# Turning half of the attention units' probabilities by VectorE and DMA in place of TensorE

### Which function is being tuned?

```python
# attention: B, H, S, D = 4, 8, 576, 64; heads 0-3 see 32 keys back, heads 4-7 see 32 keys back in steps of 4
attn = softmax(where(mask, q @ k.T / 8, -1e9)) @ v
x = attn.transpose(0, 2, 1, 3).reshape(4, 576, 512)
# first mixer
theta = x @ w_theta                                   # 512 x 512
y = w_tok_r @ (x * cos(theta)) + w_tok_i @ (x * sin(theta))   # 576 x 576 each
u = x + y
x = u + relu(u @ w_ch)
# second mixer
h = relu(x @ w_in); u, v = h[..., :512], h[..., 512:]
v = w_spatial @ layernorm(v) + b_spatial
out = (u * v) @ w_out
```

### What was edited?

From unit 12 on, TensorE no longer turns the probabilities. VectorE turns 32x32 blocks of them (`turn_blocks`) into a buffer, ScalarE issues a DMA of that buffer to DRAM (`send_blocks`), and SyncE issues three DMAs that bring the blocks back in turned order (`fetch_probs`); the value matmuls wait for these. Units from 12 on are turned at step t+2, fetched at step t+3 and multiplied at step t+4 as before; in batches 1 and 2 the turns of the three units from `at + 2` on are put among the tiles of the next batch. Odd units from 15 on score into banks 2 and 3. The last unit's values go to bank 0. Step 16 moves from behind the last mix block of batch 0 to its front. From the last value on, the ring of PSUM banks has the three old banks from the oldest and then 1, 2, 3, 4, 0. The split of u of batch 0's first part comes before the last rotate and split.

```diff
+FAR_TURN_LAG, FETCH_LAG = 2, 3
+FAR = 12
+KB, QB = TK // 32, P // 32
+BLOCK = NJ * 32
...
         def scores_at(i):
+            if i % 2 and i >= FAR + 3:
+                return TURNED
...
+        def values_at(t):
+            return SCORES if t == NU - 1 else VALUES
...
+        def turns_due(i, hold):
+            if hold:
+                return flow("turn", min(i - TURN_LAG + 1, FAR))
+            return flow("turn", i - (FAR_TURN_LAG if i - FAR_TURN_LAG >= FAR else TURN_LAG) + 1)
+        def drain(i, hold=False):
+            return turns_due(i, hold) + flow("norm", i) + flow("value", i - LAG + 1) + flow("fetch", i - FETCH_LAG + 1)
+        def step(i, hold=False):
+            return turns_due(i, hold) + flow("score", i + 1) + drain(i, hold) + ([("exp", i)] if i < NU else [])
+        def held(t):
+            return flow("turn", t + 1) + flow("fetch", t + 1)
...
-                order += step(at) + [("split", b, 1)] + step(at + 1) + [("split", b, 2), ("mix", b, 0)] + step(at + 2) + [("split", b, 3)]
+                order += (step(at) if b > 1 else []) + [("split", b, 1)] + step(at + 1) + [("split", b, 2), ("mix", b, 0)] + step(at + 2) + [("split", b, 3)]
+                order += flow("turn", NU) if n == B - 1 else []
                 order += [("mix", b, 1)] + step(at + 3) + [("mix", b, 2)]
-                order += step(at + 4) + step(at + 5) + xs_of + [("mix", b, 3), ("tile", n, 0), ("tile", n, 1), ("rotate", n, 0), ("mix", b, 4)]
+                order += step(at + 4, n < B - 1) + step(at + 5, n < B - 1) + xs_of + [("mix", b, 3), ("tile", n, 0), ("tile", n, 1), ("rotate", n, 0), ("mix", b, 4)]
+                order += held(at + 2) if n < B - 1 else []
...
+            if at > last_slot and ring is RING:
+                oldest = ring_at % len(RING)
+                ring, ring_at = RING[oldest:] + RING[:oldest] + LATER_RING, 0
...
+            def fetch_probs(t):                                   # SyncE
+                n, slot = by_dma(t), t % 2
+                sp.wait_ge(blocks_out[slot], 16 * (n // 2 + 1))
+                sp.wait_ge(values_mixed, t - 1)
+                turned = probsT[:, slot].rearrange("k j q -> k (j q)").rearrange("k (g f) -> k g f", g=QB)
+                for k in range(KB):
+                    sp.dma_start(turned[k * 32:(k + 1) * 32], blocks_d[slot, :, k * BLOCK:(k + 1) * BLOCK]
+                                 .rearrange("(g a) f -> a g f", g=QB)).then_inc(probsT_in[slot], 16)
...
+            def send_blocks(t):                                   # ScalarE
+                n, slot = by_dma(t), t % 2
+                act.wait_ge(blocks_ready, n + 1)
+                if n >= 2:
+                    act.wait_ge(probsT_in[slot], 16 * KB * (n // 2))
+                nc.scalar.dma_start(blocks_d[slot], blocks_of(t)).then_inc(blocks_out[slot], 16)
...
+            def turn_blocks(t):                                   # VectorE
+                n = by_dma(t)
+                dve.wait_ge(probs_ready, t + 1)
+                if in_ring(t):
+                    dve.wait_ge(blocks_ready, n - 1)
+                elif n:
+                    dve.wait_ge(blocks_out[(t - 1) % 2], 16 * ((n - 1) // 2 + 1))
+                nc.vector.transpose(blocks_of(t).rearrange("p (k j q) -> p j k q", k=KB, j=NJ),
+                                    probs[:, t % RP].rearrange("q j (k a) -> q j k a", k=KB)).then_inc(blocks_ready, 1)
...
             def value(t):
+                n, turned = by_dma(t), probsT[:, t % 2]
+                if n is None:
+                    pe.wait_ge(probsT_ready, t + 1)
+                else:
+                    pe.wait_ge(probsT_in[t % 2], 16 * KB * (n // 2 + 1))
...
-                if what == "turn":
+                if what == "turn" and by_dma(key[0]) is None:
                     turn(key[0])
```

More of the change, by code:

```diff
@@ L131, in build @@
              ("near", [P, P + NEAR * TK], bf16), ("mask", [P, (len(MASKS) - NEAR) * TK], bf16),
-             ("probs", [P, RP, NJ, TK], f32), ("probsT", [TK, 2, NJ, P], f32),
+             ("probs", [P, RP, NJ, TK], f32), ("pblocks", [P, KB, BLOCK], f32), ("probsT", [TK, 2, NJ, P], f32),
              ("rowmax", [P, 2, NJ], f32), ("den", [P, 2, NJ], f32), ("rden", [P, 2, NJ], f32)],
@@ L150, in build @@
         stage, bias = m["stage"], m["bias"]
-        qk, vv, near, mask, probs, probsT = (m[n] for n in ("qk", "vv", "near", "mask", "probs", "probsT"))
+        qk, vv, near, mask, probs, pblocks, probsT = (m[n] for n in ("qk", "vv", "near", "mask", "probs", "pblocks", "probsT"))
+        blocks_d = nc.dram_tensor("blocks_dram", (2, P, KB * BLOCK), f32).ap()
         rowmax, den, rden = (m[n] for n in ("rowmax", "den", "rden"))
@@ L168, in build @@
         FRONT = 2
-        RING, WHOLE_RING = (5, 6, 7), (5, 6, 7, 0, 1, 2, 3, 4)
+        RING, LATER_RING = (5, 6, 7), (1, 2, 3, 4, 0)
         SPARE = RING[-1]
         def scores_at(i):
+            if i % 2 and i >= FAR + 3:
+                return TURNED
             return EARLY_SCORES if i % 2 and i < EARLY else SCORES
+        def values_at(t):
+            return SCORES if t == NU - 1 else VALUES
         heat_ready = sem("heat_ready")
@@ L187, in build @@
                              "probs_ready", "probs_turned", "probsT_ready"))
+        blocks_ready = sem("blocks_ready")
+        blocks_out, probsT_in = ([sem(f"{name}{i}") for i in range(2)] for name in ("blocks_out", "probsT_in"))
         values_mixed, xT_ready = sem("values_mixed"), sem("xT_ready")
@@ L205, in build @@
         NB = len(blocks)
-        reached = {"turn": 0, "score": 0, "norm": 0, "value": 0}
-        follows = {"turn": "norm", "norm": "score", "value": "turn"}
+        reached = {"turn": 0, "score": 0, "norm": 0, "value": 0, "fetch": FAR}
+        follows = {"turn": "norm", "norm": "score", "value": "turn", "fetch": "turn"}
         def flow(what, upto):
@@ L258, in build @@
             if b == 0:
[L259 to L262, removed]
-            else:
-                order += step(at) + [("split", b, 1)] + step(at + 1) + [("split", b, 2), ("mix", b, 0)] + step(at + 2) + [("split", b, 3)]
+                order += step(at) + [("mix", b, 2)] + step(at + 1) + [("mix", b, 3)] + step(at + 2) + step(at + 3) + [("mix", b, 4)] + step(at + 4, True)
@@ new lines, in build @@
+                order += step(at + 5, True) + xs_of + [("mix", b, 5), ("tile", n, 0), ("tile", n, 1), ("rotate", n, 0), ("mix", b, 6)] + held(at + 2)
+                order += [("tile", n, 2), ("rotate", n, 1), ("tile", n, 3), ("rotate", n, 2)] + held(at + 3) + [("tile", n, 4), ("rotate", n, 3), ("rotate", n, 4)]
+                order += [("split", n, 0)] + held(at + 4) + step(at + 6) + [("mix", b, 7)]
+            else:
+                order += (step(at) if b > 1 else []) + [("split", b, 1)] + step(at + 1) + [("split", b, 2), ("mix", b, 0)] + step(at + 2) + [("split", b, 3)]
+                order += flow("turn", NU) if n == B - 1 else []
@@ L265, in build @@
                 order += [("mix", b, 1)] + step(at + 3) + [("mix", b, 2)]
-                order += step(at + 4) + step(at + 5) + xs_of + [("mix", b, 3), ("tile", n, 0), ("tile", n, 1), ("rotate", n, 0), ("mix", b, 4)]
+                order += step(at + 4, n < B - 1) + step(at + 5, n < B - 1) + xs_of + [("mix", b, 3), ("tile", n, 0), ("tile", n, 1), ("rotate", n, 0), ("mix", b, 4)]
+                order += held(at + 2) if n < B - 1 else []
                 order += weigh("ch") if n == B - 1 else []
-                order += [("tile", n, 2), ("rotate", n, 1), ("tile", n, 3), ("rotate", n, 2), ("mix", b, 5), ("tile", n, 4), ("rotate", n, 3), ("mix", b, 6)]
@@ L269, in build @@
-                order += [("rotate", n, 4), ("split", n, 0)]
+                order += [("tile", n, 2), ("rotate", n, 1), ("tile", n, 3), ("rotate", n, 2), ("mix", b, 5)]
+                order += held(at + 3) if n < B - 1 else []
+                order += [("tile", n, 4), ("rotate", n, 3), ("mix", b, 6)]
+                order += [("u", 0, 0)] if n == B - 1 else []
+                order += [("rotate", n, 4), ("split", n, 0)] + (held(at + 4) if n < B - 1 else [])
                 if n < B - 1:
@@ L272, in build @@
                 else:
-                    order += [("u", 0, 0), ("split", n, 1), ("mix", b, 7), ("u", 0, 1), ("split", n, 2), ("split", n, 3)] + weigh("out")
+                    order += [("split", n, 1), ("mix", b, 7), ("u", 0, 1), ("split", n, 2), ("split", n, 3)] + weigh("out")
             at += 6
@@ L305, in stores @@
             return sum(2 if s == FULL else 1 for _, s in outs[k % 2:k:2])
-        bank_of, ring_at = {}, 0
+        bank_of, ring, ring_at = {}, RING, 0
         last_user = {i: (xT_ready, NU) for i in range(VALUES + 1)}
@@ L313, in use @@
         def use(at, key, freed, count):
-            nonlocal ring_at
-            ring = RING if at < last_slot else WHOLE_RING
+            nonlocal ring, ring_at
+            if at > last_slot and ring is RING:
```

(51 more changed lines are left out.)

### What did one profiled run look like?

The page is one execution under the profiler, slowest core; times in us unless marked ns, Lnnn a source line. Parts: engine busy times, 40 slices in busy tenths (PEclk is TensorE's granted clock), DMA queues, the critical chain, the costliest instruction groups (busy, mean ns, idle before and its releaser), DMA issues.

```text
span 525.7 us, 10133 instructions
## 1 busy us (share of the span) xinstructions
PE 507.4 (97%) x4279; PEld 460.0 (88%) x4281; DVE 271.1 (52%) x507; ACT 228.4 (43%) x401; POOL 97.6 (19%) x67
## 2 busy tenths in 40 slices
PE   7879899999999999999999999999999999999996
PEld 3668789889989989889999899898998989989995
DVE  5988368565755515576226726156261462806260
ACT  3788625567544745473016552314223036224221
POOL 1677813028200550304005000000000000000000
PEclk9999999999999999999999999999999999999999
DMA  8995334004400100202004000200002000020002
GB/s 271 323 272 146 117 123 143 1 19 150 134 2 1 46 24 1 80 2 81 1 1 153 24 1 0 81 2 0 1 1 99 2 2 0 1 82 0 1 8 93
DMA packets 14285, 32.73 MB, mean 62 GB/s; under 512 B 1696, under 2 KB 2080, under 8 KB 14240
## 3 DMA queue, kind: packets, MB, share of 16 engines
q1 hardware_dynamic: 13952, 31.79, 19.7%
q10 hardware_dynamic: 288, 0.30, 0.2%
HBM read 27.36 MB, written 4.72 MB: 61 GB/s over the span
## 4 chain that ended last, share of the span: by engine, by line
PE 89%; DVE 4%; DMA 2%; POOL 2%; ACT 1%; issue 1%; DVEq 0%
PE psum L916 27%; PE psum L918 26%; PE psum L917 26%; PE psum L908 2%; PE psum L895 2%; PE psum L882 2%; DMA vv<-v_dram 2%; PE psum L1002 2%; PE psum L946 1%; DVE probs L681 1%; DVE rowmax L677 1%; PE psum L875 1%; DMA near<-near_dram 1%; POOL z_lo L456 1%; POOL probs L445 1%
## 5 line engine op out<-in xcount | busy, mean ns | idle before, releaser
L916 PE MATMUL psum<-w_tok_hi,z_hi 128*128 128x288 f32 x288 | 87.3, 303 | 2.3 <-POOL z_lo L456 1.1
L917 PE MATMUL psum<-w_tok_lo,z_hi 128*128 128x288 f32 x288 | 84.8, 294 | 0.0
L918 PE MATMUL psum<-w_tok_hi,z_lo 128*128 128x288 f32 x288 | 84.8, 294 | 0.0
L916 PEld LDWEIGHTS psum<-w_tok_hi,z_hi 128*128 128x128 f32 x288 | 54.0, 188 | 3.9 <-issue 1.4
L917 PEld LDWEIGHTS psum<-w_tok_lo,z_hi 128*128 128x128 f32 x288 | 54.1, 188 | 0.0
L918 PEld LDWEIGHTS psum<-w_tok_hi,z_lo 128*128 128x128 f32 x288 | 54.0, 188 | 0.0
L456 POOL TENSOR_TENSOR z_lo<-trig,z_hi 128x1152 fp32r<-128x1152 f32 (+2 forms) x13 | 32.2, 2478 | 60.0 <-ACT z_hi L534 59.9
L743 DVE TENSOR_TENSOR xT<-psum,xT 128x288 f32<-128x288 f32 x32 | 14.5, 456 | 53.5 <-PE psum L918 53.5
L916 PE MATMUL psum<-u_hi,w_ch_hi 128*128 128x288 f32 x128 | 37.8, 295 | 1.2 <-DVE u_lo L754 1.2
L916 PE MATMUL psum<-w_sp_hi,vn_hi 128*128 128x288 f32 x128 | 38.5, 301 | 0.0
L917 PE MATMUL psum<-w_sp_lo,vn_hi 128*128 128x288 f32 x128 | 37.7, 295 | 0.0
(11 more groups left out here) (147 smaller groups left out, 1220.9 us busy)
## 6 DMA issues: line engine op xcount, KB each, us to landing
qk<-qk_dram SPq DMA_DIRECT2D x24, 416.0 KB, 4.8
vv<-v_dram SPq DMA_DIRECT2D x24, 288.0 KB, 4.3
stage<-w_dram SPq DMA_DIRECT2D x20, 256.0 KB, 3.0
out_dram<-result SPq DMA_DIRECT2D x16, 256.0 KB, 2.0
stage<-w_dram SPq DMA_DIRECT2D x14, 288.0 KB, 6.3
out_dram<-result SPq DMA_DIRECT2D x4, 128.0 KB, 2.3
bias<-w_dram SPq DMA_DIRECT2D x1, 288.0 KB, 2.7
near<-near_dram ACTq DMA_DIRECT2D x1, 224.0 KB, 4.1
```

What stands on the lines that cost most here:

```text
L916: nc.tensor.matmul(out, sh, mh, start=(first and i == 0), stop=False)
L917: nc.tensor.matmul(out, sh, ml, start=False, stop=False)
L918: last = nc.tensor.matmul(out, sl, mh, start=False, stop=(final and i == len(steps) - 1))
```

### How fast was the old version?

| | |
|---|---|
| time, median of 3 (lowest, highest) | 530.07 us (529.26, 531.22) |
| span of the profiled execution | 525.7 us |
| TensorE matmul busy | 507.4 us (97%) |
| VectorE busy | 271.1 us (52%) |
| ScalarE busy | 228.4 us (43%) |
| GpSimd busy | 97.6 us (19%) |
| chain that ended last, TensorE's share | 89% |
| chain, VectorE / DMA / GpSimd / ScalarE | 4% / 2% / 2% / 1% |
| granted TensorE clock | 9 in all 40 slices (90% or more) |

### Did it help?

Run time went up by 0.95%.

The changed kernel took 534.47 us (median of 4 runs, 533.44 to 534.87) beside 529.66 us of the kernel before on the same chip: a ratio of 1.0095, 95% interval 1.0061 to 1.0128. The profiled execution has a span of 532.7 us, where that of the kernel before has 525.7 us.

A forecast was written before the change was run, and what follows sets the result against it. TensorE, busy for 97% of the span, was taken to bound the kernel where the change acts. Turns -7.9, small waits -1.5, unit 17's fetch wait +3.5 and other fetch waits +1 gave -4.9 us: 525.2 us, range 519 to 530.

The forecast's parts named there:

- Twelve turns of 0.66 us leave TensorE: Attention from unit 12 on: twelve turns of six transposes leave TensorE's queue, 7.9 us, all of it on the path.
- 1.5 us of small waits: TensorE's waits of 0.7 and 1.2 us mostly go, through last values in bank 0 and earlier u of batch 0.
- VectorE and ScalarE have room for their part: VectorE, busy for 52%, gains twelve block transposes; ScalarE loses twelve copies; neither should end last.
- Waits for fetches: TensorE's value matmuls: about 3.5 us at unit 17, fetched in step 20 and multiplied in step 21; 1 us elsewhere.
- A wait costs what it lasts: Unstated in the prediction: TensorE's fetch waits entered the sum as 3.5 and 1 us, with no clock term.
- It ends slower if the fetches land some 8 us behind their values: Units 15, 16, 21, 22 wait about 3.5 us each, unit 17 about 7 us: about 541.7 us; chance of slower 0.10.
- the 21 us put there: Total TensorE wait at units 15, 16, 17, 21 and 22 in the slower case, set against 9.4 us.
- the forecast gain of 9.4 us: Whole kernel: 7.9 us from turns off TensorE and 1.5 us from two waits, before any fetch waits.

### Why the forecast of 525.2 us was wrong

The main cause: units 15, 17 and 21 of the attention were turned by way of DRAM, and their blocks came back after TensorE was ready for them. It stood for 9.6 us in three waits (3.28, 4.62 and 1.70 us), and behind the first two its granted clock was halved for 6.0 and 5.5 us. With every transposition, write and read kept, but the reads of six units (these three among them) brought to a spare tensor that no value matmul waits for, and a second block buffer for unit 16, the kernel took 519.9 us beside 529.0 us before (ratio 0.9855, 0.9809 to 0.9901); as changed it took 534.5 us beside 529.7 us (1.0095).

Point by point, as the prediction had it:

- *Twelve turns of 0.66 us leave TensorE, 7.9 us on the path, and 1.5 us of small waits go too: -9.4 us.* Right, and in size within the noise. In that kernel without waits for the late reads the gain was 529.04 - 519.89 = 9.2 us by the medians and 7.7 us (5.2 to 10.1) by the ratio. The small parts alone (all turns on TensorE, the bank of the last values, the ring, the moved step and `u`) gave 529.04 - 526.98 = 2.1 us by the medians and 1.5 us (0.3 to 2.8) by the ratio of 0.9971, which leaves 7.1 or 6.1 us for the turns, beside the 7.9 us.
- *VectorE and ScalarE have room for their part and don't end last.* Right for the work: a block transposition took 0.77 us, and the kernel of 519.9 us keeps all twelve. Not for the order: VectorE could not turn unit 16's blocks before unit 15's write had left the single block buffer (4.35 us of waiting), ScalarE stood behind it, and so it copied unit 14's values out of their bank late. With the waits for the three late reads alone taken away, this copy held TensorE for 1.9 us at unit 15.
- *Waits for fetches: 3.5 us at unit 17, whose fetch and values stand in steps next to each other, and 1 us at all others, 4.5 us together.* Mis-sized, and this is the first step that failed: they were 9.6 us. Unit 17's wait was 4.62 us, near what was said and for the reason given: SyncE issued the fetch behind a load of values of the same step. Unit 15's was 3.28 us and unit 21's 1.70 us. The prediction counted the way back and left out the way there. A fetch can only be issued when the write has landed, and unit 15's write took 7.08 us where the median is 2.2 us. SyncE, in order, had stood at unit 14's fetch and then let four loads go within 1.8 us, right in front of that write. With the loads cut to an eighth (values from unit 16 on, queries and keys from unit 20 on; one run) the write took 5.5 us at most and the waits fell to 1.51 and 2.82 us: 1.8 us of each went with the loads. Why the write still took more than 2.2 us stays open; two whole loads were left in front of it.
- *A wait costs what it lasts.* Not said, but taken for granted, and the second step that failed. The clock was 0.50 behind the two long waits. TensorE was busy for 5.83 + 5.46 = 11.3 us at that clock, which is work of 5.6 us at full clock, so by this estimate 5.6 us were lost on top. With matmuls that nobody reads put into the two waits, the clock stayed at 1.00 over the stretch of steps 16 to 21, and the stretch took 58.08 us in place of 61.62 us, 3.5 us less, with the waits at least as long as before and 0.9 us of a new one at unit 16, whose values now came sooner; the time went to a ratio of 1.0047 (1.0017 to 1.0077). The Trainium skill, page "TensorE: Matmul & The Clock Gate", section "HAM oscillation — how this bites in real kernels", describes a kernel whose waits for DMA put the engine back to the low clock, so that the next piece of work starts cold; this trace agrees, with 0.50 behind the waits of 3.28 and 4.62 us.
- *It ends slower if the fetches land some 8 us behind their values, with 541.7 us.* The side was right and the way near, with a chance of 0.10 for slower: the waits were fewer and, but for the clock behind them, far less than the 21 us put there.

The stretch of steps 16 to 21 adds up: waits 3.28 + 4.62 = 7.9 us, clock +5.6 us, six turns that are gone -6 x 0.66 = -4.0 us, together +9.5 us; measured was +8.28 us. Of the 1.2 us between, 0.3 us are shorter waits elsewhere (TensorE is idle for 0.74 us of the stretch before and for 8.35 us after, 7.9 us of them in the two waits); the rest lies in its busy time and isn't taken apart. Over the whole kernel the forecast gain of 9.4 us, the waits of 9.6 us and the clock's 5.6 us come to +5.8 us, beside +4.8 us timed. Behind that stretch the change gained, as forecast: -1.80 and -1.41 us in the next two.

The timed difference of 4.8 us is smaller than the 7.0 us between the two profiles because the profiled execution of the kernel before was a short one: its span of 525.7 us, with the 1.8 us that lie between span and time in the timed runs, is some 527.5 us, 2.2 us below the median of 529.66 us. One thing stays open. Removing only the three waits gave 529.3 us (ratio 0.9976, 0.9942 to 1.001), with a mean clock between 0.986 and 0.997 from run to run; the profiled execution shows one low stretch behind a remaining wait of 1.9 us, but where the others lost theirs no trace shows. Only when ScalarE's late copy behind the single block buffer was taken away too, and the waits of units 16, 22 and 23 with it, did the gain appear; which of these brought it is not shown.

### What carries over to other kernels?

Work taken off a full engine by a detour through DRAM pays only if every hop of the detour fits between two uses: count the write, the wait of the queue that issues the read, the read, and what the loads of the same steps do to all of them, at the tightest pair of steps and not at the usual one. An in-order queue that waits for a write holds back the loads behind it and lets them go in a burst, right onto the next write. On TensorE, price a wait twice: what it lasts, and what the work behind it takes if it runs at half clock.

### What did the hardware show?

- A write of 288 KB to DRAM landed in 2.2 us at the median and in 7.1 us at the worst, at a DMA share of 0.93. The shortest landing of this route in the changed kernel, on the queues of ScalarE and SyncE, was 2.0 us, so the way there and back took 4.0 us at least. The Trainium skill, page "DMA: Bandwidth & Descriptors", section "Anatomy of one DMA — SWDGE (gpsimd) path", has about 2.0 us as the fixed part of a DMA on GpSimd's path, which no DMA of this route took.
- Shorter waits can be followed by a low clock too. After a wait of 1.9 us (with three reads that nobody waited for) 3.4 us stood at 0.50, and after one of 2.0 us (with unread matmuls in the two long waits) 3.5 us stood at 0.58; both stretches began some 1.5 to 1.8 us after the wait's end, with the values themselves at full clock. Behind 1.51 us (with small loads) and 1.70 us (unit 21 of the changed kernel) the values ran at full clock too. Each of these is one execution.
